# One scatter per step of the transform, x loaded first and in halves, a wait per table, and the expert products inside the first 24-point part

### What does this kernel compute?

```python
X = np.fft.fft(np.fft.fft(x, axis=1), axis=2).real           # 2-D transform of each batch
xn = X / (norm(X) + 1e-6); en = emb / (norm(emb) + 1e-6)      # X as 12288 rows of 256
logits = xn @ en.T / tau                                      # 8 experts
expert = argmax(logits); gate = softmax(logits)[expert]
Y[row] = gate[row] * (relu(X[row] @ w1[expert]) @ w2[expert])  # 256 -> 1024 -> 256
Y_prev = Y shifted by one position in its batch
k = relu((mu_k*Y + (1-mu_k)*Y_prev) @ w_k)                     # channel mix
out = sigmoid((mu_r*Y + (1-mu_r)*Y_prev) @ w_r) * ((k*k) @ w_v)
```

### What was edited?

GpSimd sends one scatter per chunk and one per frequency step, each behind a wait on that chunk's or step's semaphore, and runs through the rows of all batches with one counter. What is left goes out with four per expert block, each behind one part of the low weights (`w_low`). `place` and `gate`, `rank_a` and `rank_b`, `norm` and `total` move to other chunks of the 24-point part. Batch 0's first quarter of `x` is loaded in two halves right behind `f1`; `g_tab` and `f2` come later, and `f3` in two pieces with a semaphore each. `f1` has its own semaphore, so PE no longer waits for the small tables. Three matmuls on zeros (`WARM`) and a copy on ACT run first. `experts()` is cut in two, behind chunks 5 and 6 of batch 0. The loads and splits of the channel mix weights come two blocks later.

```diff
-LEAD = 17
-IN_FFT = 12
-RES_AT, RES_PER = (4, 5, 6, 7), 6
-C_SPLIT_AT = (12, 13, 14)
+LEAD = 18
+WARM = 3
+F3_FIRST = 4
+RES_PER = 4
+C_SPLIT_AT = (14, 15, 16)
...
+            pe.wait_ge(s_zero, 1)
+            for n in range(WARM):
+                mm(ps[:, 7, 0:2 * P], ab_buf[2][:, 0, 0:P], ab_buf[2][:, 0, 0:2 * P], start=True, stop=True)
+            pe.wait_ge(s_f1, 16)
...
+                    if b == 0 and c == 5:
+                        experts_a()
+                    if b == 0 and c == 6:
+                        experts_b()
-                    if b and c == 4:
+                    if b and c == 2:
                         rank_a(b - 1)
-                    if b and c == 6:
+                    if b and c == 3:
                         rank_b(b - 1)
...
-                    if b and c == 5:
+                    if b == 0 and c == 4:
+                        experts_a()
+                    if b and c == 4:
                         norm(b - 1)
+                    if b and c == 5:
+                        place(b - 1)
+                    if b and c == 7:
+                        gate(b - 1)
                 if b == 0:
-                    experts()
+                    experts_b()
...
-                    if b and st == 1:
-                        place(b - 1)
-                    if b and st == 2:
-                        gate(b - 1)
...
-                    if b == B - 1 and st == NK - 2:
+                    if b == B - 1 and st == NK - 1:
                         rows_in(0, 0)
...
             for b in range(B):
-                if b:
-                    scatter_rows(b - 1, 0, IN_FFT)
+                if b >= 2:
+                    for c in range(NC):
+                        pool.wait_ge(d0_ready, b * NC + c + 1)
+                        scatter_row()
+                if b >= 1:
+                    for k2 in range(NK - 1):
+                        pool.wait_ge(eo_ready, b * NK + k2 + 1 + PRIME)
+                        scatter_row()
                 pool.wait_ge(ss_done, (b + 1) * N2 + PRIME)
                 g.tensor_tensor(rinv, sumsq, half[:], ALU.pow).then_inc(r_norm, 1)
-                if b:
-                    scatter_rows(b - 1, IN_FFT, N2)
...
-                if i in RES_AT:
-                    n = RES_AT.index(i)
-                    scatter_rows(B - 1, n * RES_PER, (n + 1) * RES_PER)
+                for k in range(min(RES_PER, B * N2 - sent[0])):
+                    pool.wait_ge(w_low, (i + 1) * WP + k + 1)
+                    scatter_row()
```

More of the change, by code:

```diff
@@ L168, in fft_moe_channel_mix @@
         zrow = sb("zrow", [1, D])
+        warm = sb("warm", [1, 1])
         tailc = sb("tailc", [P, HB, ROW])
@@ L284, in fft_moe_channel_mix @@
         s_tab = sem("s_tab")
+        s_f1 = sem("s_f1")
+        s_f3 = sem("s_f3")
+        x_first = sem("x_first")
         s_emb = sem("s_emb")
@@ L429, in _ @@
             load_x(0, 1)
+            load_x(0, 2)
+            sp.dma_start(g_tab, tab["c_g"]).then_inc(s_g, 16)
+            load_x(0, 3)
             sp.dma_start(f2[:], tab["c_f2"]).then_inc(s_fft, 16)
-            load_x(0, 2)
-            load_x(0, 3)
-            sp.dma_start(f3[:], tab["c_f3"]).then_inc(s_fft, 16)
+            sp.dma_start(f3[:, 0:F3_FIRST], tab["c_f3"][:, 0:F3_FIRST]).then_inc(s_fft, 16)
+            sp.dma_start(f3[:, F3_FIRST:NK], tab["c_f3"][:, F3_FIRST:NK]).then_inc(s_f3, 16)
             for dst, src in ((idc, "c_id"), (before, "c_before"), (ones, "c_ones"), (tri, "c_tri")):
@@ L585, in rows_in @@
                 last.then_inc(m_xtr, 1)
+            pe.wait_ge(s_zero, 1)
+            for n in range(WARM):
+                mm(ps[:, 7, 0:2 * P], ab_buf[2][:, 0, 0:P], ab_buf[2][:, 0, 0:2 * P], start=True, stop=True)
+            pe.wait_ge(s_f1, 16)
             for b in range(B):
                 for c in range(NC):
+                    if b == 0 and c == 0:
+                        pe.wait_ge(x_first, 16)
+                    if b == 0 and c == 1:
+                        pe.wait_ge(x_in[0], 16)
                     if c % 2 == 0:
-                        pe.wait_ge(x_in[c // 2], 16 * (b + 1))
+                        if b or c:
+                            pe.wait_ge(x_in[c // 2], 16 * (b + 1))
                         pe.wait_ge(s_pad, c // 2 + 1)
@@ L632, in sequence_dft @@
                     pe.wait_ge(ab_ready[k2 % 2], ab_count(k2, b))
+                    if b == 0 and k2 == F3_FIRST:
+                        pe.wait_ge(s_f3, 16)
                     pe.wait_ge(eo_ready, b * NK + max(k2 - 1, 0) + PRIME)
@@ L751, in _ @@
             act.wait_ge(s_zero, 2)
+            copy(warm[:], zrow[:, 0:1])
             def exponential(b):
@@ L808, in _ @@
                         w_high_part(0, 0, st - (NK - 3))
-                    if b == B - 1 and st == NK - 1:
+                    if b == B - 1 and st == NK:
                         rows_a(0)
@@ L1237, in _, with scatter_row @@
             last_row, last_result = pool.to_reg(E * CAPR - 1), pool.to_reg(NROWS - 1)
-            def scatter_rows(b, t0, t1):
-                if t0 == 0:
+            sent = [0]
+            def scatter_row():
+                b, t = divmod(sent[0], N2)
+                sent[0] += 1
+                if t == 0:
                     pool.wait_ge(gate_done, b + 1)
                     pool.wait_ge(pos_ready, b + 1)
[L1244 to L1247, removed]
+                g.indirect_dma_start(out=rows, in_=xr[XB[b]][:, SLOTS[t], :], in_offset=None,
+                                     out_offset=bass.IndirectOffsetOnAxis(ap=pos[:, b * N2 + t:b * N2 + t + 1], axis=0),
+                                     bounds_check=last_row, oob_is_err=False).then_inc(rows_out[b], 16)
             for b in range(B):
-                if b:
-                    scatter_rows(b - 1, 0, IN_FFT)
+                if b >= 2:
[6 more added lines that the diff above has]
+                        scatter_row()
                 pool.wait_ge(ss_done, (b + 1) * N2 + PRIME)
                 g.tensor_tensor(rinv, sumsq, half[:], ALU.pow).then_inc(r_norm, 1)
-                if b:
-                    scatter_rows(b - 1, IN_FFT, N2)
             moe_flat = moe.rearrange("b r c -> (b r) c")
```

21 lines of the change are left out of this document (11 added, 10 removed).

### Where does the old version spend its time?

The page is one execution under the profiler, slowest core; times in us unless marked ns, Lnnn a source line. Parts: engine busy times, 40 slices in busy tenths (PEclk is TensorE's granted clock), DMA queues, the critical chain, the costliest instruction groups (busy, mean ns, idle before and its releaser), DMA issues.

```text
span 1565.1 us, 29572 instructions
## 1 busy us (share of the span) xinstructions
PE 1469.8 (94%) x10702; PEld 1394.9 (89%) x10702; DVE 1022.6 (65%) x1789; ACT 872.3 (56%) x1682; POOL 248.0 (16%) x225
## 2 busy tenths in 40 slices
PE   6987759899999999999999979999999999999998
PEld 6876648899999999999999978989898989898998
DVE  4755637576666666666666647767767676767674
ACT  2552427455666666656656636655555565656563
POOL 2134441463141111111111110000000000000000
PEclk9988988899999999999999999999999999999999
DMA  8314143577766566566556612121212121212110
GB/s 239 85 47 136 45 182 118 194 245 254 301 233 226 205 215 242 197 213 238 212 208 228 229 35 41 28 55 27 54 27 54 27 54 27 54 27 54 35 32 28
DMA packets 103508, 201.48 MB, mean 129 GB/s; under 512 B 65702, under 2 KB 79893, under 8 KB 94744
## 3 DMA queue, kind: packets, MB, share of 16 engines
q1 hardware_dynamic: 93560, 175.43, 35.3%
q0 software_dynamic: 9888, 25.28, 4.4%
HBM read 160.44 MB, written 42.06 MB: 129 GB/s over the span
## 4 chain that ended last, share of the span: by engine, by line
PE 71%; DVE 16%; issue 4%; ACT 3%; another core or an unknown queue 3%; DMA 1%; SPq 1%; DVEq 0%; POOL 0%; POOLq 0%; ACTq 0%
PE ps L576 61%; DVE k_split L1195 7%; DVE k2f L1202 6%; PE ps L636 3%; PE ps L602 3%; PE ps L584 1%; PE ps L625 1%; PE ps L626 1%; ACT k_split L883 1%; ACT relu L889 1%; DMA we_raw<-w_e 1%; DVE zv L1085 0%; DVE zu L1085 0%; DVE we L1066 0%
## 5 line engine op out<-in xcount | busy, mean ns | idle before, releaser
L576 PE MATMUL ps<-we,ht 128*128 128x256 f32 x2640 | 336.6, 286 | 8.4 <-issue 6.2
L576 PEld LDWEIGHTS ps<-we,ht 128*128 128x128 f32 x2640 | 325.0, 191 | 10.5 <-issue 7.6
L576 PE MATMUL ps<-xgt,we 128*128 128x256 f32 x2640 | 324.1, 282 | 3.9 <-DVE we L1066 3.8
L576 PEld LDWEIGHTS ps<-xgt,we 128*128 128x128 f32 x2640 | 318.5, 190 | 4.3 <-issue 4.2
L576 PE MATMUL ps<-w_split,k_split 128*128 128x256 f32 x2304 | 282.7, 284 | 3.7 <-DVE k_split L1195 3.4
L576 PEld LDWEIGHTS ps<-w_split,k_split 128*128 128x128 f32 x2304 | 277.7, 192 | 8.6 <-DVE k_split L1195 8.6
L1136 DVE SCALAR_TENSOR_TENSOR ht<-ps,ht 128x512 fp32r<-128x512 f32 x220 | 146.6, 685 | 211.7 <-ACT ht L819 202.1
L576 PE MATMUL ps<-x_split,w_split 128*128 128x512 f32 x1152 | 267.9, 392 | 13.0 <-DVE x_split L1189 13.0
L1066 DVE TENSOR_TENSOR we<-we_raw,we 128x1024 fp32r<-128x1024 f32 x220 | 263.3, 1217 | 18.8 <-ACT we L761 18.3
L576 PEld LDWEIGHTS ps<-x_split,w_split 128*128 128x128 f32 x1152 | 216.3, 189 | 57.3 <-issue 13.2
L761 ACT CAST we<-we_raw 128x1024 fp32r<-128x1024 f32 x220 | 226.1, 1055 | 4.1 <-DMA we_raw<-w_e 4.1
(11 more groups left out here) (131 smaller groups left out, 1253.3 us busy)
## 6 DMA issues: line engine op xcount, KB each, us to landing
we_raw<-w_e SPq DMA_DIRECT2D x55, 2048.0 KB
xg<-rows SPq DMA_DIRECT2D x55, 258.0 KB
xin<-x SPq DMA_DIRECT2D x16, 768.0 KB, 9.2
xm<-moe SPq DMA_DIRECT2D x96, 128.0 KB, 3.3
out<-yc SPq DMA_DIRECT2D x24, 512.0 KB, 3.3
rows<-tailc SPq DMA_DIRECT2D x9, 258.0 KB
moe<-yo,ids POOLq DMA_INDIRECT x110
f<-c_f SPq DMA_DIRECT2D x1, 1664.0 KB, 16.8
```

The lines of the kernel that those rows point to most:

```text
L576: ins = mm(o, a(i), b_(k), start=first_ and n == 0, stop=last_ and n == 2)
```

### What were the times without the change?

| | us |
|---|---|
| median of 3 runs | 1565.24 |
| lowest, highest | 1559.79, 1574.24 |
| the profiled execution | 1567.33 |
| span in its trace | 1565.1 |
| PE busy (share of span) | 1469.8 (94%) |
| DVE, ACT, GpSimd busy | 1022.6, 872.3, 248.0 |
| mean granted clock of TensorE | 0.971 of full |

### What did the forecast say?

It took PE's late announcements of finished work during back-to-back scatters as the bound. Terms −4.5 −7.5 −10.4 −9.9 −7.4 −7.6 +0.9 −2.8 sum to −49.2, from 1567.33 to 1518 us; range 1498 to 1548.

### What happened to the run time?

| | before | after |
|---|---|---|
| median of 10 runs each, us | 1566.11 | 1508.46 |
| lowest, highest | 1559.79, 1574.24 | 1505.34, 1510.7 |
| the profiled execution | 1567.33 | 1510.66 |
| span in its trace | 1565.1 | 1508.5 |
| mean granted clock | 0.971 | 0.984 |

The account below looks back on a forecast made before the run.

Parts of the forecast that it names:

- Fetched instructions: Rival for the stalls: instructions that come late by DMA; only the front is gained, about 1563 us; chance 0.11.
- A fixed delay per scatter: Rival: each scatter costs PE a fixed delay, however spaced, up to its own 1.28 us; 1624 us; chance 0.05.
- Half stays: Rival: half of the transform's 42.8 us scatter delay stays despite the spacing; 1539 us; chance 0.12.
- The spacing is enough: Transform: one scatter per 1.83 us chunk or 2 us step takes off nearly all delay; 1 us per stretch stays.
- F1: Frequency steps of batch 1: 35.5 to 28.0 us, −7.5.
- F2: Frequency steps of batch 2: 40.9 to 30.5 us, −10.4, with 2.5 left for the block tables on DVE.
- F3: Frequency steps of batch 3: 42.7 to 32.8 us, −9.9, with 3.8 of waiting and 1 for later row transposes.
- Routing moved: 24-point parts: moved `place` can make DVE the bound near the end, +0.9 us in each of three parts.
- The front: Batch 0's start: earlier loads let the frequency steps start at 26.4 instead of 30.9 us, −4.5.
- Expert blocks: Scatter losses in the blocks: 22.3 us before, 19.5 after (15.5 of it from 22 scatters back to back), −2.8.
- the first rival: The long scatter run in the expert blocks costs nothing, so 15.5 us more go: 1503 us; chance 0.12.
- Late loads: Second block's weights, loaded later, land about the first block's start, ACT needing them some 3 us in: cost nothing.

Follow-up runs that it names:

- experiment 1: The changed kernel with the old GpSimd program (runs of 12 scatters, six per block in blocks 4 to 7): median 1558.9 us, 0.9961 of before.
- experiment 5: The changed kernel plus 12 indirect DMAs back to back in batch 0's frequency steps: those steps took 36.9 us, against 27.0 without.
- experiment 9: The changed kernel plus 12 indirect DMAs, one behind each of batch 0's frequency steps: those steps took 27.0 us, as without them.
- experiment 4: The changed kernel with the first block's four rows' scatters and first two results sent before the last batch's power: median 1503.74 us, 0.9604 of before.
- the second comparison in experiment 4: The changed kernel and the later-power version timed again on one chip, five runs each: 1507.08 us (0.9698) and 1503.51 us (0.9669).
- The first run of 4: In the changed kernel with frequency-step scatters in runs of 4 (batch 1), 6 (batch 2), 8 and 4 (batch 3): span 1526.7 us, one execution.

### Why was the prediction right, and where it missed?

- **"While scatters go out back to back, PE's announcement of finished work arrives late"**: right, and experiments 1, 5 and 9 show from both sides that the run of scatters brings the lateness (put back, put elsewhere, spaced). That it is the announcement and not PE itself can be read from before's own trace, though the prediction names the wrong matmul. DVE's copy at 96.20 belongs to the step whose last matmul starts at 91.00, not to the one at 92.97, and ACT's at 97.63 to the `sequence_dft` at 91.25:

```profile
91.00 0.41 PE L626 MATMUL ps<-f,zv 128*128 128x144 f32 x2
...
91.25 1.14 PE L636 MATMUL ps<-ab,f 128*128 128x290 f32 x4
...
92.23 0.41 PE L625 MATMUL ps<-f,zu 128*128 128x146 f32 x2
```

  PE went on to the next step's matmuls (92.23 to 93.38) while DVE and ACT still waited for these two, some 5 us behind the ends of these matmuls. The profile models a matmul's end, but the later starts are recorded. Whether PE sends late or the waiters see it late, no trace here tells. *Fetched instructions* as the cause: in experiment 1 PE, ACT and DVE run the same programs as in after, and the stalls are back; the fetches' 34 and 26 packets are the same in the pages of before and after. *A fixed delay per scatter* fell: 12 spaced ones in batch 0's steps cost 0.0. *Half stays* fell.
- **The spacing is enough**: right. 1 us per stretch was left for it; about nothing stayed. The granted clock in these stretches is 0.94, 0.92 and 0.94, where above 0.93 was expected. F1 came out 1.0 better than forecast. F3 came out 1.3 better. F2 came out 1.4 worse (31.9, not 30.5): the 2.5 us for the block tables was too little. Without any scatter delay it is 31.9 − 27.0 = 4.9.
- **Routing moved, +0.9 each**: right in batch 1 (19.9). Those of batches 2 and 3, with their scatters, took 0.2 and 0.4 more.
- **The front, −4.5**: gave −2.0 in the profiled execution. First chunk at 5.69 (forecast about 5, though its own 430 KB at 200 KB/us behind 2 us give 4.2), chunk 2 at 11.19 (10.6), frequency steps at 28.94 (26.4). The failed step is a chunk at 1.83 us. That was a row at full clock. Chunks 2 to 5 took 9.01 us, not 7.3, as the clock fell behind PE's pause of 1.72 us (start:end, columns as above):

```profile
11.00:14.00 3.00, 2.81 (x16) 2.81 (x17) 2.87 (x6) 0.00 (x0) 0.51 (x2) 0.65 0.95 240
```

  From 14 to 17 us it was 0.78. On the chip of the second comparison in experiment 4, PE had no such pause, the clock stayed at 1.00 up to 17 us, and the same kernel's steps began at 27.53, 1.1 us behind the forecast. The load's rate was as forecast, 302 GB/s beside the 295 of the earlier trace rows:

```profile
10.00:24.00 14.00, 12.81 (x99) 12.70 (x99) 11.33 (x19) 2.39 (x5) 1.17 (x3) 0.88 1.00 302
```

  By the Trainium skill's 358 GB/s ("DMA: Bandwidth & Descriptors", Specifications) the steps would have started 3 us before the forecast; they started 2.5 behind it, and the row decided rightly.
- **Expert blocks, −2.8**: the step that missed most. It came to −12.4. 22.3 us lost before became 10.7 (9.0 + 1.7), where 19.5 were forecast. Of the 8.8 us between, 6.5 are the run: "after 22 scatters back to back" counted a block's rows as due when the block starts, while their waits come true 6 to 13 us into it (experiment 4: 208.36 to 215.34 in a block from 202.34). GpSimd had caught up after 14. These cost 0.64 us each, near the 0.70 forecast. Another 1.0 is the paced scatters, which cost nothing (258.45 to 365.25), and 1.3 the weights. The last 0.8 of the 9.6 below is the first block, which reached its transposes after 7.2 us, not 8.1. That the run in these blocks costs something, against the first rival, is shown by experiment 4: with the run shorter, 7.1 became 1.7, and the median fell by 3.6. But no fixed price per scatter stands behind these terms. Experiment 1 has before's run of 16 and its bursts of six, and lost 5.6 and 3.0 in the periods in which before lost 11.3 and 8.0, 0.35 us a scatter where the prediction took 0.70. Behind the first block's start its trace has 1301.6 us, as long as after's 1301.9. So how much of the −12.4 is GpSimd's new program, and how much differs from one execution to the next, stays open.
- **Late loads, nothing**: borne out; the first block waits 3.99 us for DVE's weights where it waited 3.77.

The misses add up: front +2.5, F1 −1.0, F2 +1.4, F3 −1.3, 24-point parts +0.6, blocks −9.6 (1301.9 against 1311.5) is −7.4, and −49.2 − 7.4 is the −56.6 between the spans. The measured 1508.46 lies inside the stated range, 10 us under the forecast of 1518 and 5 us over the 1503 of the first rival. The blocks' term alone is 9.6 too high. That the other five come to no more than +2.2 together is luck, as their signs differ, and the remaining 2.2 us are the profiled execution's distance from the median.

### What carries over to other kernels?

Before work is costed by its own duration, look at who goes silent while it runs: GpSimd was busy 16% here, had 0% of the chain that ended last, and its 12 scatters in a row took 7 to 12 us from every stretch of short, tightly coupled steps. Space indirect DMAs to one per 1.6 to 2 us, place what they wait for early enough that they never catch up in a run, and send by plain DMAs what needs no indices (12 in a row, gone in 6.6 us, cost nothing here). When a queue that was paced by waits falls behind, count its backlog by when each wait comes true, not by when its block begins.

### What did the runs show that was not expected?

- Twelve indirect DMAs cost 9.9 us at 1.28 us spacing, whether or not rows were written (36.9 and 36.8 us), and 0.0 at 1.97. The same bytes by direct DMAs from GpSimd or SP cost 0. The first run of 4, and the first five scatters of a longer run, show no delay; it comes with the later ones. I read this as requests that pile up behind GpSimd and are worked off at about one per 1.5 us (an estimate from the +2.5 at 1.44 and the +1.1 at 1.57), with PE's semaphore traffic held up meanwhile; no run here looked inside, and where the two meet stays open.
- The same frequency steps take 27.0 or 25.3 us. The difference is the granted clock at their start. In after, PE idles 3.33 us before them, and the first 4 us run at 0.74 and 0.50 of full; on the second chip of experiment 4 the pause was 3.36 us, the clock stayed at 1.00, and the stretch took 25.3. After, then the same kernel on that chip:

```profile
75.80:77.80 2.00, 1.96 (x12) 2.00 (x13) 1.03 (x7) 0.53 (x3) 0.00 (x0) 0.74 0.43 107
77.80:79.80 2.00, 2.00 (x6) 1.54 (x6) 0.89 (x3) 0.00 (x0) 0.00 (x0) 0.50 0.03 8
```

```profile
74.50:99.80 25.30, 25.19 (x149) 21.80 (x150) 16.92 (x82) 18.83 (x99) 11.40 (x12) 1.00 0.19 65
```

  So 1.7 us of this stretch hang on whether the clock drops around that pause, and a cost that one execution shows is uncertain by as much. What tells the executions apart was not found.
